# Attention stages interleaved with an MLP: two groups per pair, three MLP steps apart, on other PSUM banks

## The chip, the cores and the metric

One NeuronCore of a Trainium2 chip runs the whole program. The metric is the device time of one execution, in microseconds. TensorE does matrix products into PSUM banks; its matmul queue is called PE and its weight loads PEld. VectorE (DVE) and ScalarE (ACT) read PSUM, GpSimd (POOL) works on SBUF alone, and SyncE (SP) issues the transfers. Every engine runs its own instructions strictly in the order in which they are written, and they meet only at semaphores.

## The reference

Three layers follow one another: a gated linear attention, an MLP with layer norm, and a mixer whose second half is an MLP of the same shape. The batch is 4, there are 8 heads of 48, the sequence has 768 positions and the model width is 384.

```python
f = 1.0 / (1.0 + np.exp(-f_logit))
for t in range(S):
    state = f[:, :, t, :, None] * state + np.einsum('bhd,bhe->bhde', k[:, :, t], v[:, :, t])
    y[:, :, t] = np.einsum('bhd,bhde->bhe', q[:, :, t], state)
...
xn = (x - mu) / np.sqrt(var + 1e-06) * g_ln
x = x + np.maximum(xn @ w_ch1, 0.0) @ w_ch2
...
h = np.maximum(xt @ w_tok1, 0.0) @ w_tok2
u = x + h.transpose(0, 2, 1)
out = u + np.maximum(u @ m_ch1, 0.0) @ m_ch2
```

## The kernel before

**Units.** The recurrence is done in chunks of 128 positions. A *half* `n` is one batch and 384 positions (three chunks); there are 8 halves (`HALVES`). In each half the 8 heads are taken as 4 *pairs*; an *item* `m` (0 to 31) is one pair of one half, so items 4n to 4n+3 make up half n.

**One item, five stages on TensorE.** `keys` transposes the decayed keys into bank `ring[0]`; `score` multiplies keys by queries for both heads into `ring[1]` and `ring[2]`; `state` multiplies keys by values into `ring[1]`; `product` multiplies scores by values and adds the queries on the state, into `ring[0]`; `tile` transposes the result into `ring[2]`. Each stage has partners that stand at the same place of the other engines' lists. At `score` of item m, DVE masks both heads' scores (two operations) and then works ahead for item m+2: three scans (`decay`) and two of three reciprocals (`inverse`); ACT makes the gate (`gate`) of item m+2 and POOL its queries (`decay_queries`). At `state` DVE makes the running sums and the state, then the last reciprocal and the decayed keys of item m+2. At `keys` ACT copies the transposed keys (`k_tok`), at `product` it copies the result (`y_t`), at `tile` it copies into `x`.

**The MLP steps.** A half's first MLP is 12 steps (`NF`). Step f issues on TensorE, in this order: `up` of step f+1 (9 matmuls), the attention stages that the plan puts at this step, `down` of step f (9 matmuls), and at three of the steps `block_input`: three transposes of one third k of the next half's normalised input. The result of `up` is split by ACT (`hid_hi`) and DVE (`hid_lo`), that of `block_input` by ACT (`act_hi`) and DVE (`act_lo`). `up` of a half's first step needs all three thirds. The two banks `hid_banks` take `up` and `block_input` in turns. Statistics, normalisation and the three inputs of the next half are placed by four constants, `STATS_AT, NORM_AT, INPUT_AT, INPUT2_AT`: at steps 5, 6 and 7 to 9 in the first MLP.

**The order.** The stages of half 0 run first, on their own (the *opening*), with four weight pieces split between them (`stages(..., {2: 0, 5: 1, 9: 2, 13: 3})`: ACT makes `w_hi` and POOL `w_lo` behind the stage with that number). The stages of half n, 1 to 7, are spread by `stage_plan` as evenly as 20 stages go over 12 steps (6 steps for half 1) of the MLP of half n-1. `attention_stages` sets their order: keys, score, product of the item before, state, tile of the item before; the last product and tile of a half end its list. `load_item(m)` on SP waits for the product of item m-4 before it refills that buffer, and stands behind the weight loads of the opening, which wait for POOL.

Of the kernel before, what the change touches and what calls it, by code (L numbers as in the profile page):

```python
# [1 line left out]

# [11 lines left out]
P = 128  # L14
# [35 lines left out]

def attention_stages(n):
    out = []
    for m in range(n * PAIRS, (n + 1) * PAIRS):
        first = m == n * PAIRS
        out += [("keys", m), ("score", m)]
        out += [] if first else [("product", m - 1)]
        out += [("state", m)]
        out += [] if first else [("tile", m - 1)]  # L60
    return out + [("product", m), ("tile", m)]

def stage_plan():
    plan = {}
    for n in range(1, HALVES):
        begin = 0 if n == 1 else 12 * (n - 1) - 6
        steps = range(begin, 12 * (n - 1) + 6)
        stages = attention_stages(n)  # L70
        for i, s in enumerate(steps):
            plan.setdefault(s, []).extend(stages[len(stages) * i // len(steps):len(stages) * (i + 1) // len(steps)])
    return plan


PLAN = stage_plan()
STATS_AT, NORM_AT, INPUT_AT, INPUT2_AT = 5, 6, 7, 6

# [40 lines left out]
def build_program(nc, q_t, k_t, f_t, v_n, v_t, g_ln, w_ch1, w_ch2, w_tok1, w_tok2, m_ch1, m_ch2,  # L121
# [9 lines left out]
    with base:  # L131
# [114 lines left out]
            n = m // PAIRS  # L246
            return n // 2, n % 2, m % PAIRS, m % LR


        def products_before(m):  # L250
            return m if m % PAIRS == 0 else m - 1

        def wpiece(g):
            if g < 2 * KD or g >= 2 * KD + 2:
                a, c = (w_ch1, w_ch2) if g < 2 * KD else (m_ch1, m_ch2)
# [96 lines left out]
        @block.gpsimd  # L352
        def _(engine):
            po = Once(engine)

            def split_weight(r, g):
                _, hi, lo, _ = wpiece(g)
                po.wait_ge(s_whi, n_w(r, g))
                engine.tensor_tensor(lo, wstage(g), hi.bitcast(F32), ALU.subtract).then_inc(s_wlo)  # L359

            def decay_queries(m):
                i = m % LR
                po.wait_ge(s_decay, HC * (m + 1))
                po.wait_ge(s_kqv[i], 48 * (m // LR + 1))
                engine.tensor_tensor(qs[:, i, :], qs[:, i, :], fs[:, i, :], ALU.mult).then_inc(s_qd)  # L365

            def stages(at, extra=()):
                for s, what in enumerate(at):
                    if what[0] == "score" and what[1] + 2 < ITEMS:
                        decay_queries(what[1] + 2)  # L370
                    if s in extra:
                        split_weight(0, extra[s])

            def power(r, n):
                b, cs = n // 2, slice(n % 2 * HC, (n % 2 + 1) * HC)
                po.wait_ge(s_var, r * HALVES + n + 1)
                po.wait_ge(s_ones, 3)
                engine.tensor_tensor(rstd[:, b, cs], rstd[:, b, cs], half[:, cs], ALU.pow).then_inc(s_rstd)

            def block1(r):  # L380
                power(r, 0)
                for n in range(HALVES):
                    for f in range(NF):
                        if r == 0:
                            stages(PLAN.get(n * NF + f, ()))
                        if r == 0 and n == 0 and f in (1, 3):
                            split_weight(0, 4 + f // 2)
                        if n + 1 < HALVES and f == STATS_AT:
                            power(r, n + 1)
                        if n + 1 == HALVES and f == 0 and r == 0:  # L390
                            po.wait_ge(s_worst1, 1)
                            engine.partition_all_reduce(worst_all[:, :], worst1[:, :], P, RMAX).then_inc(s_worst_all)
                        if n + 1 == HALVES and f in (2, 5):
                            split_weight(r, 2 * KD + f // 3)
                for g in range(2 * KD + 2, PIECES):
                    split_weight(r, g)

            for dst, value in ((least[:, :], DECAY_MIN), (half[:, :], -0.5), (worst[:, :], 0.0)):
                engine.memset(dst, value).then_inc(s_ones)
            decay_queries(0)  # L400
            decay_queries(1)
            stages(attention_stages(0), {2: 0, 5: 1, 9: 2, 13: 3})
            block1(0)

            po.wait_ge(s_flag, 1)
            bad = engine.value_load(flag[0:1, 0:1], min_val=0, max_val=1)
            with engine.If(bad != 0):
                for g in range(2 * KD):
                    split_weight(1, g)
                block1(1)  # L410
# [3 lines left out]
        def _(engine):  # L414
# [20 lines left out]
            def stages(at, extra=()):  # L435
                for s, what in enumerate(at):
                    m = what[1]
                    i = m % LR
                    b, h, p, _ = item(m)
                    if what[0] == "keys":  # L440
                        chunks = HC - h
                        ac.wait_ge(s_keys_t, m + 1)
                        if m >= 2:
                            ac.wait_ge(s_kv, m - 1)
                        engine.activation(k_tok[:, m % 2, 0:chunks, :].rearrange("p c r -> p (c r)"),
                                          ring[0][:, 0:chunks * ROWS], ACT.Copy).then_inc(s_k_tok)
                    if what[0] == "score" and m + 2 < ITEMS:
                        gate(m + 2)
                    if what[0] == "product":
                        ac.wait_ge(s_y, m + 1)  # L450
                        if m >= 2:
                            ac.wait_ge(s_y_tok, m - 1)
                        engine.activation(y_t[:, m % 2, :], ring[0][0:ROWS, 0:HT], ACT.Copy).then_inc(s_y_t)
                    if what[0] == "tile":
                        src = ring[2][:, 0:HC * P].rearrange("p (c h w) -> p c h w", c=HC, h=2)[:, :, :, 0:D]
                        dst = x[:, b, h * HC:(h + 1) * HC, p * PW:(p + 1) * PW].rearrange("p c (h w) -> p c h w", h=2)
                        ac.wait_ge(s_y_tok, m + 1)
                        engine.activation(dst, src, ACT.Copy).then_inc(s_x)
                    if s in extra:
                        split_weight(0, extra[s])  # L460
# [82 lines left out]

            gate(0)
            gate(1)
            stages(attention_stages(0), {2: 0, 5: 1, 9: 2, 13: 3})
            body(0)

            ac.wait_ge(s_flag, 1)
# [9 lines left out]
        def _(engine):  # L559
# [24 lines left out]

            def states(m):
                b, h, p, i = item(m)
                chunks, g0, pb = HC - h, h * HC, ring[1]
                ve.wait_ge(s_kv, m + 1)
                if m:
                    ve.wait_ge(s_state, m)  # L590
# [203 lines left out]
            for c in range(HC):  # L794
                inverse(1, c)
            decay_keys(1)
            stages(attention_stages(0))
            body(0)

            ve.wait_ge(s_flag, 1)  # L800
# [7 lines left out]
        def _(engine):  # L808
            te = Once(engine)

            def stages(at):
                for what in at:
                    m = what[1]
                    b, h, p, i = item(m)
                    if what[0] == "keys":
                        chunks = HC - h
                        te.wait_ge(s_kd, m + 1)
                        te.wait_ge(s_const, 64)
                        if m:
                            te.wait_ge(s_y_t, products_before(m))  # L820
                        for c in range(chunks):
                            t = engine.transpose(ring[0][:, c * ROWS:(c + 1) * ROWS], ks[:, i, c * CH:(c + 1) * CH],
                                                 ident[0:ROWS, 0:ROWS])
# [1 line left out]
                    if what[0] == "score":  # L825
                        te.wait_ge(s_kd, m + 1)
                        te.wait_ge(s_qd, m + 1)
                        if m:
                            te.wait_ge(s_sums, n_sums(m - 1))
                            te.wait_ge(s_x, products_before(m))  # L830

                        for c in range(HC):
                            cols = slice(c * CH, (c + 1) * CH)
# [4 lines left out]
                    if what[0] == "state":  # L838
                        chunks = HC - h
                        te.wait_ge(s_k_tok, m + 1)  # L840
                        te.wait_ge(s_kqv[i], 48 * (m // LR + 1))
                        te.wait_ge(s_masked, 2 * m + 1)

                        for c in range(chunks):
                            for j, rows in enumerate((slice(0, ROW_B), slice(ROW_B, ROWS))):
                                t = engine.matmul(ring[1][rows, c * D:(c + 1) * D], k_tok[:, m % 2, c, rows],  # L846
                                                  vs[:, i, c, j * D:(j + 1) * D], start=True, stop=True)
                        t.then_inc(s_kv)
                    if what[0] == "product":
                        after = min(m + 2, (m // PAIRS + 1) * PAIRS)  # L850
                        te.wait_ge(s_k_tok, after)
                        te.wait_ge(s_masked, 2 * (m + 1))
                        for c in range(HC):
                            for j, (lo, hi) in enumerate(HEADS):
# [10 lines left out]
                                                      stop=c == HC - 1, skip_group_check=True)  # L865
                        t.then_inc(s_y)
                    if what[0] == "tile":
                        after = min(m + 2, (m // PAIRS + 1) * PAIRS)
                        te.wait_ge(s_y_t, m + 1)
                        te.wait_ge(s_masked, 2 * after)  # L870
                        for c in range(HC):
                            t = engine.transpose(ring[2][:, c * P:c * P + ROWS], y_t[:, m % 2, c * CH:(c + 1) * CH],  # L872
                                                 ident[0:ROWS, 0:ROWS])
                        t.then_inc(s_y_tok)

# [146 lines left out]
                                                  rows2[:, :], start=True, stop=True)  # L1022
                        m.then_inc(s_gpe)

            stages(attention_stages(0))
            body(0)

            te.wait_ge(s_flag, 1)
# [50 lines left out]
```

## Time and profile before

| | us |
|---|---|
| median of 3 runs | 880.97 (879.77 to 881.35) |
| the profiled execution | 879.1 |
| its span, first to last instruction | 877.3 |
| opening, up to the layer norm of half 0 | 0 to 57 |
| first MLP with attention between | 64 to 446 |
| token mixing | 495 to 560 |
| second MLP | 560 to 877 |
| PE busy over the span | 810.9 (92%) |

The profile was taken on one execution whose own time, 879.1, lies 1.9 below the median; its span leaves out what comes before the first and after the last instruction. The window view gives the busy time of each engine in a stretch, the timeline the instructions one by one with the idle time before them and its releaser in brackets.

### The profile page before, as it was taken

How to read it: one execution, taken by the hardware profiler on the slowest of the kernel's cores; microseconds unless marked ns; L12 is line 12 of the kernel's file. 1: busy time of each engine (PE TensorE's matmuls, PEld its weight loads, DVE VectorE, ACT ScalarE, POOL GpSimd, SP SyncE). 2: the span in 40 equal slices, each digit the busy share in tenths (PEclk: the TensorE clock that was granted, in tenths of full speed). 3: DMA queues.
4: the chain of work that ended last, by engine and by line, in shares of the span. 5: the costliest groups of instructions: out<-in, count | busy, mean ns of one | idle time of the engine just before them, and what ended most of it. 6: DMA issues, size and time to landing. Idle time of an engine off the chain costs nothing.

```text
span 877.3 us, 13070 instructions
## 1 busy us (share of the span) xinstructions
PE 810.9 (92%) x5472; PEld 765.8 (87%) x5472; DVE 427.2 (49%) x858; ACT 208.1 (24%) x415; POOL 89.1 (10%) x62
## 2 busy tenths in 40 slices
PE   2659999999999999999999788999999999999996
PEld 2438889898898988989899788899999999999996
DVE  6867686755767657674331666422222232222221
ACT  2313322222322223222223333112212121121210
POOL 2512200100001000000003333000000000000000
PEclk9999999999999999999999989999999999999999
DMA  7351312122121221230002130000000000000000
GB/s 199 107 160 31 92 32 62 31 62 61 31 63 31 61 62 31 61 104 1 1 1 72 40 105 0 1 1 28 1 28 1 28 28 1 28 1 28 1 28 31
DMA packets 34258, 38.01 MB, mean 43 GB/s; under 512 B 15249, under 2 KB 33169, under 8 KB 34193
## 3 DMA queue, kind: packets, MB, share of 16 engines
q1 hardware_dynamic: 34192, 37.11, 14.0%
q8 instruction: 45, 0.74, 0.4%
q14 instruction: 21, 0.16, 0.1%
HBM read 32.38 MB, written 4.72 MB: 42 GB/s over the span
## 4 chain that ended last, share of the span: by engine, by line
PE 86%; DVE 5%; issue 2%; DMA 2%; ACT 2%; POOL 1%; SPq 1%; DVEq 0%; POOLq 0%
PE bank L930 12%; PE bank L915 12%; PE bank L917 12%; PE bank L916 11%; PE bank L931 11%; PE bank L932 11%; DVE xs_lo L695 3%; PE bank L856 2%; PE bank L863 2%; PE bank L835 2%; PE bank L903 2%; PE bank L872 1%; PE bank L846 1%; DMA vs<-in_v_n 1%; DMA fs<-in_f_t 1%
## 5 line engine op out<-in xcount | busy, mean ns | idle before, releaser
L676 DVE SCALAR_TENSOR_TENSOR hid_lo<-bank,hid_hi 128x384 fp32r<-128x384 f32 x192 | 106.9, 557 | 336.9 <-ACT hid_hi L479 336.9
L930 PE MATMUL bank<-w_hi,hid_hi 128*128 128x384 f32 x576 | 200.2, 348 | 0.0
L479 ACT ACTIVATE hid_hi<-bank 128x384 fp32r<-128x384 f32 x192 | 94.3, 491 | 445.2 <-PE bank L917 445.2
L915 PE MATMUL bank<-act_hi,w_hi 128*128 128x384 f32 x576 | 197.3, 342 | 2.5 <-DVE act_lo L668 1.4
L917 PE MATMUL bank<-act_hi,w_lo 128*128 128x384 f32 x576 | 193.8, 336 | 0.0
L916 PE MATMUL bank<-act_lo,w_hi 128*128 128x384 f32 x576 | 193.3, 336 | 0.0
L932 PE MATMUL bank<-w_hi,hid_lo 128*128 128x384 f32 x576 | 192.8, 335 | 0.0
L931 PE MATMUL bank<-w_lo,hid_hi 128*128 128x384 f32 x576 | 192.7, 335 | 0.0
L930 PEld LDWEIGHTS bank<-w_hi,hid_hi 128*128 128x128 f32 x576 | 108.1, 188 | 6.4 <-issue 3.1
L915 PEld LDWEIGHTS bank<-act_hi,w_hi 128*128 128x128 f32 x576 | 108.9, 189 | 3.1 <-DVE act_lo L668 1.7
L916 PEld LDWEIGHTS bank<-act_lo,w_hi 128*128 128x128 f32 x576 | 108.9, 189 | 0.0
L917 PEld LDWEIGHTS bank<-act_hi,w_lo 128*128 128x128 f32 x576 | 108.7, 189 | 0.0
L931 PEld LDWEIGHTS bank<-w_lo,hid_hi 128*128 128x128 f32 x576 | 108.3, 188 | 0.0
L932 PEld LDWEIGHTS bank<-w_hi,hid_lo 128*128 128x128 f32 x576 | 108.1, 188 | 0.0
L576 DVE RECIPROCAL inv<-fs 112x128 f32<-112x128 f32 x96 | 85.6, 922 | 0.0
L365 POOL TENSOR_TENSOR qs<-qs,fs 112x384 f32<-112x384 f32 x32 | 32.3, 1008 | 245.2 <-DVE fs L568 230.0
L359 POOL TENSOR_TENSOR w_lo<-stage,w_hi 128x1536 fp32r<-128x1536 f32 x12 | 42.2, 3531 | 38.5 <-ACT w_hi L433 38.5
L835 PE MATMUL bank<-qs,ks 48*128 48x128 f32 x384 | 32.9, 308 | 8.4 <-DVE sums L599 8.4
L835 PEld LDWEIGHTS bank<-qs,ks 48*128 48x128 f32 x384 | 26.5, 204 | 14.3 <-POOL qs L365 6.2
L568 DVE TENSOR_TENSOR_SCAN fs<-fs,least 112x128 f32<-112x128 f32 x96 | 33.6, 407 | 10.7 <-ACT fs L420 10.6
L695 DVE TENSOR_TENSOR xs_lo<-x,xs_hi 128x384 fp32r<-128x384 f32 x24 | 31.5, 1330 | 9.8 <-ACT xs_hi L492 9.8
L619 DVE TENSOR_TENSOR scores<-bank,mask 128x384 f32<-128x384 f32 x64 | 32.6, 551 | 0.5
(65 smaller groups left out, 679.9 us busy)
## 6 DMA issues: line engine op xcount, KB each, us to landing
fs<-in_f_t SPq DMA_DIRECT2D x32, 168.0 KB, 2.4
ks<-in_k_t SPq DMA_DIRECT2D x32, 168.0 KB, 2.6
qs<-in_q_t SPq DMA_DIRECT2D x32, 168.0 KB, 3.0
vs<-in_v_n SPq DMA_DIRECT2D x32, 144.0 KB, 3.2
stage<-in_w_ch SPq DMA_DIRECT2D x6, 768.0 KB, 5.4
stage<-in_m_ch SPq DMA_DIRECT2D x6, 768.0 KB, 4.5
out<-o_sb SPq DMA_DIRECT2D x24, 192.0 KB, 2.0
stage<-in_w_tok SPq DMA_DIRECT2D x2, 768.0 KB, 6.6
```

Of the source, the lines that this page charges most:

```text
L359: engine.tensor_tensor(lo, wstage(g), hi.bitcast(F32), ALU.subtract).then_inc(s_wlo)
L479: engine.activation(hid_hi[:, t % HID, :], src[:, 0:HT], ACT.Relu).then_inc(s_hid_hi)
L576: engine.reciprocal(inv[:, m % 2, cols], fs[:, m % LR, cols]).then_inc(s_inv)
L676: engine.scalar_tensor_tensor(hid_lo[:, t % HID, :], src, 0.0, hid_hi[:, t % HID, :].bitcast(F32), ALU.max, ALU.subtract).then_inc(s_hid)
L695: engine.tensor_tensor(xs_lo[:, t % HC, :], x[:, b, c, :], xs_hi[:, t % HC, :].bitcast(F32), ALU.subtract).then_inc(s_xs)
L835: t = engine.matmul(ring[1 + j][:, cols], ks[lo:hi, i, cols], qs[lo:hi, i, cols], start=True, stop=True)
L915: engine.matmul(pb[:, 0:HT], w1_hi[:, k, cols], hi, start=k == 0, stop=False)
L916: engine.matmul(pb[:, 0:HT], w1_hi[:, k, cols], lo, start=False, stop=False)
L917: m = engine.matmul(pb[:, 0:HT], w1_lo[:, k, cols], hi, start=False, stop=k == KD - 1)
L930: engine.matmul(dst, hid_hi[:, i, cols], w2_hi[:, f, :], start=f == 0, stop=False)
L931: engine.matmul(dst, hid_hi[:, i, cols], w2_lo[:, f, :], start=False, stop=False)
L932: m = engine.matmul(dst, hid_lo[:, i, cols], w2_hi[:, f, :], start=False, stop=f == NF - 1)
```

## The change

The stages keep their work and get another order, other steps and other banks.

- `stage_plan` no longer spreads a list. Each item has two groups: first `product(m-1), score(m), keys(m)`, then `tile(m-1), state(m)`. From item 8 on the first group stands at step 3m-20 and the second at 3m-18, counted over all halves; items 4 to 7 go at steps 0 to 4. An item's product therefore always follows one item later, across the halves too.
- In the opening, `opening_stages` puts score ahead of keys.
- State goes to `ring[2]` and tile to `ring[1]`; the waits on TensorE are rewritten for that, with counts taken from the written order (`BEFORE`).
- Statistics, norm and inputs of the first MLP stand one step later: 6, 7, and 8 to 10.

```diff
-def attention_stages(n):
+def opening_stages():
     out = []
-    for m in range(n * PAIRS, (n + 1) * PAIRS):
-        first = m == n * PAIRS
-        out += [("keys", m), ("score", m)]
-        out += [] if first else [("product", m - 1)]
+    for m in range(PAIRS):
+        out += [("score", m), ("keys", m)]
+        out += [("product", m - 1)] if m else []
         out += [("state", m)]
-        out += [] if first else [("tile", m - 1)]
+        out += [("tile", m - 1)] if m else []
     return out + [("product", m), ("tile", m)]
...
 def stage_plan():
     plan = {}
-    for n in range(1, HALVES):
-        begin = 0 if n == 1 else 12 * (n - 1) - 6
-        steps = range(begin, 12 * (n - 1) + 6)
-        stages = attention_stages(n)
-        for i, s in enumerate(steps):
-            plan.setdefault(s, []).extend(stages[len(stages) * i // len(steps):len(stages) * (i + 1) // len(steps)])
+    for m in range(PAIRS, ITEMS + 1):
+        first, second = [], []
+        if m > PAIRS:
+            first.append(("product", m - 1))
+            second.append(("tile", m - 1))
+        if m < ITEMS:
+            first += [("score", m), ("keys", m)]
+            second.append(("state", m))
+        i = 2 * (m - PAIRS)
+        early = m < 2 * PAIRS
+        plan.setdefault(5 * i // 8 if early else 3 * m - 20, []).extend(first)
+        plan.setdefault(5 * (i + 1) // 8 if early else 3 * m - 18, []).extend(second)
     return plan
...
-STATS_AT, NORM_AT, INPUT_AT, INPUT2_AT = 5, 6, 7, 6
+BEFORE = stages_before()
+STATS_AT, NORM_AT, INPUT_AT, INPUT2_AT = 6, 7, 8, 6
...
-                        if m:
-                            te.wait_ge(s_y_t, products_before(m))
+                        te.wait_ge(s_k_tok, m)
+                        te.wait_ge(s_y_t, before["product"])
...
                         if m:
+                            te.wait_ge(s_masked, 2 * m)
                             te.wait_ge(s_sums, n_sums(m - 1))
-                            te.wait_ge(s_x, products_before(m))
+                        te.wait_ge(s_x, before["tile"])
...
-                        te.wait_ge(s_masked, 2 * m + 1)
+                        te.wait_ge(s_masked, 2 * (m + 1))
...
-                                t = engine.matmul(ring[1][rows, c * D:(c + 1) * D], k_tok[:, m % 2, c, rows],
+                                t = engine.matmul(ring[2][rows, c * D:(c + 1) * D], k_tok[:, m % 2, c, rows],
...
-                        after = min(m + 2, (m // PAIRS + 1) * PAIRS)
-                        te.wait_ge(s_k_tok, after)
+                        te.wait_ge(s_k_tok, before["keys"])
+                        te.wait_ge(s_y_t, m)
...
-                        after = min(m + 2, (m // PAIRS + 1) * PAIRS)
                         te.wait_ge(s_y_t, m + 1)
-                        te.wait_ge(s_masked, 2 * after)
+                        te.wait_ge(s_masked, 2 * before["score"] - 1)
+                        te.wait_ge(s_x, m)
...
-                            t = engine.transpose(ring[2][:, c * P:c * P + ROWS], y_t[:, m % 2, c * CH:(c + 1) * CH],
+                            t = engine.transpose(ring[1][:, c * P:c * P + ROWS], y_t[:, m % 2, c * CH:(c + 1) * CH],
```

What this moves is read best at three places. The first is TensorE at the end of a half, around the last of the three input transposes; in the program before (L903 is `block_input`, L915 to L917 are `up`, L930 to L932 `down`):

```order
L932 MATMUL bank<-w_hi,hid_lo 128x384
L903 MATMUL bank<-ident,norm 128x128 [waits s_act]
L903 MATMUL bank<-ident,norm 128x128 x2
L915 MATMUL bank<-act_hi,w_hi 128x384 [waits s_hid]
L916 MATMUL bank<-act_lo,w_hi 128x384
L917 MATMUL bank<-act_hi,w_lo 128x384
```

The same place of the changed program, in which L920, L932 to L934 and L947 to L949 are those three:

```order
L949 MATMUL bank<-w_hi,hid_lo 128x384
L920 MATMUL bank<-ident,norm 128x128 [waits s_act]
L920 MATMUL bank<-ident,norm 128x128 x2
L932 MATMUL bank<-act_hi,w_hi 128x384 [waits s_act,s_hid]
L933 MATMUL bank<-act_lo,w_hi 128x384
L934 MATMUL bank<-act_hi,w_lo 128x384
```

Before, the `up` behind the last transposes was that of the same half's last step; now it is the next half's first, which waits for `s_act`, the split of just those transposes.

The second is VectorE at the same place, with `act_lo` (L668 before, L683 after) of the last two thirds; before:

```order
L576 RECIPROCAL inv<-fs 112x128 [waits s_worst,s_kd,s_decay]
L576 RECIPROCAL inv<-fs 112x128 [waits s_decay]
L668 SCALAR_TENSOR_TENSOR act_lo<-bank,g_sb,act_hi 128x384 [waits s_act_hi]
L676 SCALAR_TENSOR_TENSOR hid_lo<-bank,hid_hi 128x384 [waits s_hid_hi]
L668 SCALAR_TENSOR_TENSOR act_lo<-bank,g_sb,act_hi 128x384 [waits s_act_hi]
```

And after:

```order
L634 TENSOR_TENSOR scores<-bank,mask 128x384 [waits s_y,s_score]
L634 TENSOR_TENSOR scores<-bank,mask 128x384
L583 SCALAR_TENSOR_TENSOR fs<-fs,least 112x128 [waits s_gate]
L583 SCALAR_TENSOR_TENSOR fs<-fs,least 112x128 x2
L591 RECIPROCAL inv<-fs 112x128 [waits s_worst,s_kd,s_decay]
L591 RECIPROCAL inv<-fs 112x128 [waits s_decay]
L683 SCALAR_TENSOR_TENSOR act_lo<-bank,g_sb,act_hi 128x384 [waits s_act_hi]
```

The last third's `act_lo` stood behind one `hid_lo`; now the masks, scans and two reciprocals of a score stage stand directly ahead of it.

The third is ScalarE in the opening, from the copy of item 2's keys on (L445 `k_tok`, L420 `gate`, L433 `w_hi`, L453 `y_t`, L458 `x`); before:

```order
L445 ACTIVATE k_tok<-bank 128x336 [waits s_kv,s_keys_t]
L420 ACTIVATE fs<-fs 112x384 [waits s_f0]
L433 ACTIVATE w_hi<-stage 128x1536 [waits s_stage0]
L453 ACTIVATE y_t<-bank 112x384 [waits s_y]
L458 ACTIVATE x<-bank 128x3x96 [waits s_y_tok]
L445 ACTIVATE k_tok<-bank 128x336 [waits s_kv,s_keys_t]
L433 ACTIVATE w_hi<-stage 128x1536 [waits s_stage1]
L420 ACTIVATE fs<-fs 112x384 [waits s_f1]
```

And after (L460, L435, L448, L468 and L473 in the same roles):

```order
L435 ACTIVATE fs<-fs 112x384 [waits s_f0]
L460 ACTIVATE k_tok<-bank 128x336 [waits s_kv,s_keys_t]
L448 ACTIVATE w_hi<-stage 128x1536 [waits s_stage0]
L468 ACTIVATE y_t<-bank 112x384 [waits s_y]
L473 ACTIVATE x<-bank 128x3x96 [waits s_y_tok]
L435 ACTIVATE fs<-fs 112x384 [waits s_f1]
L448 ACTIVATE w_hi<-stage 128x1536 [waits s_stage1]
L460 ACTIVATE k_tok<-bank 128x336 [waits s_kv,s_keys_t]
```

The gates of items 4 and 5 moved ahead of the key copies of items 2 and 3, and the second of them took a weight piece along. On POOL, likewise, the queries of item 5 moved ahead of the fourth weight piece, which before was worked directly behind the third.

## Rows read from the trace of the kernel before

**Rows 1.** The page: busy time, share of the span and instructions of each engine.

```profile
PE 810.9 (92%) x5472; PEld 765.8 (87%) x5472; DVE 427.2 (49%) x858; ACT 208.1 (24%) x415; POOL 89.1 (10%) x62
```

**Rows 2.** Windows: stretch, length, PE, PEld, DVE, ACT, POOL busy, clock, DMA.

```profile
64.00:115.00 51.00, 47.65 (x395) 42.95 (x396) 36.76 (x83) 15.18 (x32) 12.81 (x8) 1.00 0.19 54
115.00:446.00 331.00, 323.16 (x2522) 294.36 (x2521) 204.60 (x467) 82.91 (x184) 26.36 (x27) 1.00 0.16 46
```

**Rows 3.** Waits of PE from 115 to 446: total us, times, longest.

```profile
PE bank L846 <- DVE scores L619: 4.3, 5, 0.9
PE bank L872 <- ACT y_t L453: 3.5, 6, 0.6
```

**Rows 4.** Timeline of ACT in the opening: start, us, instruction, idle before.

```profile
39.76 0.45 ACT L445 ACTIVATE k_tok<-bank 128x336 f32<-128x336 f32 x1
40.10 1.47 ACT L433 ACTIVATE w_hi<-stage 128x1536 fp32r<-128x1536 f32 x1
47.72 0.52 ACT L420 ACTIVATE fs<-fs 112x384 f32<-112x384 f32 x1 [6.14 <-DMA fs<-in_f_t]
...
54.58 0.41 ACT L458 ACTIVATE x<-bank 128x288 f32<-128x288 f32 x1 [0.91 <-PE bank L872]
```

**Rows 5.** Timeline of DVE and of POOL in the opening, at item 2's state.

```profile
39.97 5.72 DVE L607 TENSOR_TENSOR state<-sums,fs 112x144 f32<-112x144 f32 x1
...
38.71 6.82 POOL L359 TENSOR_TENSOR w_lo<-stage,w_hi 128x1536 fp32r<-128x1536 f32 x2
```

**Rows 6.** Timeline of PE in the opening: state and product of item 3.

```profile
47.83 0.85 PE L846 MATMUL bank<-vs,k_tok 128*64 128x48 f32 x12 [0.99 <-DVE scores L619]
...
49.43 1.54 PE L856 MATMUL bank<-scores,vs 128*64 128x128 f32 x12
52.05 1.09 PE L863 MATMUL bank<-qs,state 48*48 48x128 f32 x8 [1.07 <-DVE state L607]
```

**Rows 7.** Timeline of DVE: a norm, then a score stage and the split behind it.

```profile
106.20 1.25 DVE L657 TENSOR_SCALAR norm<-x,stat,rstd 128x384 f32<-128x384 f32 x3
...
116.71 1.01 DVE L619 TENSOR_TENSOR scores<-bank,mask 128x384 f32<-128x384 f32 x2
117.64 1.05 DVE L568 TENSOR_TENSOR_SCAN fs<-fs,least 112x128 f32<-112x128 f32 x3
118.60 1.74 DVE L576 RECIPROCAL inv<-fs 112x128 f32<-112x128 f32 x2
120.26 0.52 DVE L668 SCALAR_TENSOR_TENSOR act_lo<-bank,g_sb,act_hi 128x384 fp32r<-128x384 f32 x1
```

**Rows 8.** Timeline of PE: keys, score, the first of nine matmuls of down, transposes.

```profile
114.36 0.45 PE L822 MATMUL bank<-ident,ks 112*128 112x112 f32 x3
114.74 0.94 PE L835 MATMUL bank<-qs,ks 48*128 48x128 f32 x12
115.61 0.45 PE L930 MATMUL bank<-w_hi,hid_hi 128*128 128x384 f32 x1
...
117.28 0.49 PE L903 MATMUL bank<-ident,norm 128*128 128x128 f32 x3
```

**Rows 9.** Chain that ended last, in order of time, where the second MLP begins.

```profile
561.76 0.56 PE bank L903 x3
562.34 0.50 ACT act_hi L470
562.87 0.57 DVE act_lo L671
563.48 0.44 PE bank L915
```

**Rows 10.** Windows in the token mixing and behind it, and the longest PE waits there.

```profile
504.00:508.00 4.00, 4.00 (x14) 4.00 (x14) 1.60 (x4) 1.05 (x3) 0.00 (x0) 0.50 0.54 187
...
560.00:564.00 4.00, 2.20 (x14) 1.46 (x13) 2.23 (x4) 1.47 (x3) 0.00 (x0) 1.00 0.00 0
...
PE bank L960 <- DVE xs_lo L695: 10.5, 4, 2.8
```

More of the change, by code:

```diff
@@ L1 @@
+import itertools
 from contextlib import ExitStack
@@ L66, in stage_plan, with stages_before @@
     plan = {}
-    for n in range(1, HALVES):
-        begin = 0 if n == 1 else 12 * (n - 1) - 6
-        steps = range(begin, 12 * (n - 1) + 6)
-        stages = attention_stages(n)
-        for i, s in enumerate(steps):
-            plan.setdefault(s, []).extend(stages[len(stages) * i // len(steps):len(stages) * (i + 1) // len(steps)])
+    for m in range(PAIRS, ITEMS + 1):
[10 more added lines that the diff above has]
+        plan.setdefault(5 * (i + 1) // 8 if early else 3 * m - 18, []).extend(second)
     return plan
 PLAN = stage_plan()
-STATS_AT, NORM_AT, INPUT_AT, INPUT2_AT = 5, 6, 7, 6
+def stages_before():
+    before, count = {}, dict.fromkeys(("keys", "score", "state", "product", "tile"), 0)
+    for what in itertools.chain(opening_stages(), *(PLAN[s] for s in sorted(PLAN))):
+        before[what] = dict(count)
+        count[what[0]] += 1
+    return before
+BEFORE = stages_before()
+STATS_AT, NORM_AT, INPUT_AT, INPUT2_AT = 6, 7, 8, 6
 def bank_uses():
@@ L247, in item @@
             return n // 2, n % 2, m % PAIRS, m % LR
-        def products_before(m):
-            return m if m % PAIRS == 0 else m - 1
         def wpiece(g):
@@ L401, in _ @@
             decay_queries(1)
-            stages(attention_stages(0), {2: 0, 5: 1, 9: 2, 13: 3})
+            stages(opening_stages(), {2: 0, 5: 1, 9: 2, 13: 3})
             block1(0)
@@ L454, in stages @@
                     if what[0] == "tile":
-                        src = ring[2][:, 0:HC * P].rearrange("p (c h w) -> p c h w", c=HC, h=2)[:, :, :, 0:D]
+                        src = ring[1][:, 0:HC * P].rearrange("p (c h w) -> p c h w", c=HC, h=2)[:, :, :, 0:D]
                         dst = x[:, b, h * HC:(h + 1) * HC, p * PW:(p + 1) * PW].rearrange("p c (h w) -> p c h w", h=2)
@@ L545, in _ @@
             gate(1)
-            stages(attention_stages(0), {2: 0, 5: 1, 9: 2, 13: 3})
+            stages(opening_stages(), {2: 0, 5: 1, 9: 2, 13: 3})
             body(0)
@@ L586, in states @@
                 b, h, p, i = item(m)
-                chunks, g0, pb = HC - h, h * HC, ring[1]
+                chunks, g0, pb = HC - h, h * HC, ring[2]
                 ve.wait_ge(s_kv, m + 1)
@@ L796, in _ @@
             decay_keys(1)
-            stages(attention_stages(0))
+            stages(opening_stages())
             body(0)
@@ L814, in stages @@
                     b, h, p, i = item(m)
+                    before = BEFORE[what]
                     if what[0] == "keys":
@@ L1023, in recurrent @@
                         m.then_inc(s_gpe)
-            stages(attention_stages(0))
+            stages(opening_stages())
             body(0)
```

## The prediction, made before the result was known

> **What bounds the kernel now.** I read the page's busy times first: TensorE works in 810.9 of 877.3 us of the span, every other engine in under half [rows 1]. So a change of order can give or take only what TensorE idles, or the clock at which it works. Then I read the windows, to see where it idles. In the stretch that the change rearranges, from 115 to 446 us, it is busy for 323.16 of 331.0, so 7.84 us are lost there in six halves; in the 51 us before that, in which half 0's MLP runs with half 1's attention, 3.35 us [rows 2]. The view of its waits names the 7.8: 4.3 for the score masks, ahead of state, and 3.5 for the copy of the result, ahead of tile [rows 3]. Both are stages that stand directly behind the stage they need. The opening, up to 57 us, is another matter: there is no MLP to hide anything, and a transfer, ScalarE's list and POOL's weight pieces hand the time on to one another [rows 4, 5].
>
> **What goes.** In the new plan every stage needs results of another group, with at least one up and one down between, some 3 us of matmuls. Masks end 1 us after the score and the copy of a product takes half a microsecond, so I take both waits [rows 3] as gone: **-7.8**. At best the PE also gains by fewer switches between MLP and stages (a half has 8 groups in place of 11 or 12 places); no row prices that alone, so I set it at 0, with -3 as the far end, half a microsecond a half. The bank swap by itself moves no work; the added waits (masks of the item before, x of the item before, keys copy) are for things done a group earlier, so 0. In the first six steps, where items 4 to 7 are packed closer than later and two weight pieces still run on POOL, state again follows its own masks at steps 0 and 1 and two products meet their states late. Replayed it loses about what it lost before: **+0.5**, from -1.5 to +2; the 3.35 us of that stretch [rows 2] are the size of it.
>
> **What the later inputs cost.** This is the largest term. Inputs stand at steps 8, 9 and 10 in place of 7 to 9. Before, a full up and down stood between the last transposes and the next half's first up, and no wait shows there. Now that up is the very next instruction on TensorE, and it waits for the split of those transposes; behind it are queued down of step 11 and all the rest. Where the second MLP begins, this chain runs with nothing in its way [rows 9]: transposes at 561.76, ACT 562.34, DVE 562.87, first matmul 563.48, so 1.72 us from the transposes to the up. Three transposes alone take the queue 0.26 us, so 1.5 us are lost.
>
> At six of the seven half boundaries DVE isn't free, since step 10 also holds a first group (3m-20 is 10 for m = 10, and so on to m = 30). Its `act_lo` stands behind that score's masks, scans and reciprocals. On DVE these take 120.26 - 116.71 = 3.55 us [rows 7]. From the end of the score's issue: the masks start about 0.12 later (0.94 of the score less its 0.87 of issue [rows 8], and 0.05 of semaphore), `act_lo` starts at 3.67 and with its 0.52 and another 0.1 the up can go at 4.3. TensorE meanwhile has keys (114.74 - 114.36 = 0.38), down (117.28 - 115.61 = 1.67) and the transposes (0.26): 2.3 us [rows 8]. It waits **2.0 us**. For the last of the six (m = 30) there is no item 32 to work ahead for, so only the masks run and 1.5 is left; the seventh boundary has no stages, 1.5 again. Sum: 5 x 2.0 + 2 x 1.5 = **+13.0**. Bounds: 7 x 1.5 = 10.5 and 7 x 2.3 = 16.
>
> A smaller wait of the same kind: at step 7 the norm (1.25 [rows 7]) stands behind a score's 3.55 on DVE, and `hid_lo` of the up of step 9 behind both; the up of step 10 needs its bank. DVE needs 0.12 + 3.55 + 1.25 + 0.5 + 0.1 = 5.5 us, and the statistics of step 6 make it some 0.4 late; TensorE has keys, down, up, down and transposes, 0.38 + 1.67 + 1.6 + 1.67 + 0.26 = 5.6. It waits 0.3 in six halves: **+1.8** (0 to 4).
>
> **What the clock adds.** In the token mixing PE waits four times for 2.4 to 2.8 us, 10.5 in all, and soon after the granted clock stands at 0.50 (1.2 of 2.4 GHz), as from 504 to 508; in the waits of some 1.5 us behind 560 it stays at 1.00 [rows 10]. The new waits of 2.0 lie between. At 0.50, 14 matmuls filled 4 us; at nine in 1.67 [rows 8] they take 2.6, so a fall costs 1.4. I take three falls in the five long waits: **+4.2**, from 0 to seven falls, 10.
>
> **The opening.** ScalarE's list now has the gate of item 5 and the fourth `w_hi` ahead of the copy of item 3's keys. That copy ran at 39.76; the gate ran at 47.72, when its transfer had landed [rows 4], and the transfer is issued behind a weight load that waits for POOL, which the change does not hasten. So gate 47.7 to 48.2, `w_hi` 1.47 to 49.7, keys 50.1. Behind the copy wait product 2 and state 3 on TensorE. Product 2 takes what product 3 takes, 1.54 + 1.09, to 52.7; from state 3's start to product 3's it was 49.43 - 47.83 = 1.6 [rows 6], so product 3 starts at 54.3. From there to the last copy into x it was 54.58 - 49.43 = 5.15 with 1.07 waited for the state [rows 4, 6]; that wait is covered now, so x is done 4.1 later, at 58.4 in place of 54.6: **+3.8**. Nothing later takes this back, since the first up waits for statistics, norm and split of just that tile. Bounds: -3.0 (next sentences) and +6, if the gate of item 4, which in the same way moved ahead of item 2's keys, adds its own delay.
>
> There is a case for the opposite sign. DVE's state of item 2 took 5.72 us and ended at 45.69, just behind POOL's two weight pieces, which ended at 45.53; POOL's order now puts the queries of item 5 between those two [rows 5], so that state would be released after the first of them, some 3 us sooner. If state 2 is what held the opening back, it ends 3 us earlier. The Trainium skill, page "SBUF — State Buffer", section "SBUF: two separate sides", gives the rule: a GpSimd operation and a VectorE operation with two SBUF inputs exclude each other for a whole instruction. The trace agrees (0.16 us from POOL's end to the state's). By that rule alone the opening would be -3 in place of +3.8; I hold with the later keys, since product 2 needs them whatever state 2 does.
>
> **The sum.** -7.8 + 0.5 + 13.0 + 1.8 + 4.2 + 3.8 = **+15.5 us**. Against the profiled execution's 879.1 that is 894.6; the median of the runs lies 1.9 above that execution, so I forecast **896.5**, slower.
>
> **Rivals.**
> 1. The clock holds: waits of 2.0 behave like those of 1.5. The sum loses 4.2: 892.3. For it speaks that such a wait comes once in some 57 us of steady work; against it that 2.4 was enough.
> 2. The opening is released by POOL, -3 in place of +3.8: 889.7. For it speaks the row of 5.72 us, against it the place of the keys' copy.
> 3. The change doesn't do what it says: the 7.8 of waits come back at the new places (a group meets results that are a step too young), or the clock falls at every boundary. 7.8 more: 904.3.
> 4. Faster than before: the boundary is covered. Were the last split as early as before, no wait of 2.0 and no fall would come, and 896.5 - 13.0 - 4.2 = 879.3; with the opening at -3 it is 872.5. The point of decision: with the opening at -3 and no fall, the other terms make -8.5, so the seven waits must average under about 0.95 us each to show as faster. With free engines it was 1.5 [rows 9], and TensorE has no other instruction to take meanwhile, so I give this little.
>
> **How the numbers follow.** Forecast, with one to five falls: 0.58. Rival 1: 0.16. Rival 2: 0.09. Rival 3: 0.10. Rival 4: 0.07. The range leaves out the outer part of rival 3 and rival 4: 886 to 907. The low end is rival 2 with part of the switch gain; the high end is the forecast with the upper bounds of boundary (+3) and clock (+6), and holds rival 3. A measurement of this kernel tells 0.2%, 1.8 us, from no change: faster by more than that 0.05 (most of rival 4), within it 0.03, slower 0.92.
>
> **What would show it.** Right: on PE, a wait of 1.5 to 2.1 us for `act_lo` at the first `up` of each of the seven halves after the first, with DVE's reciprocals directly ahead of `act_lo` in five of them; the waits for masks ahead of state and for the copy ahead of tile gone from 120 us on; clock slices under 1.00 within the first MLP; the last copy into x of the opening near 58.4, and ScalarE's gate of item 5 waiting for its transfer with the keys' copy behind it. Wrong: no wait at those ups, or one under 1 us; an opening that ends before 55; new waits at product or score in steady state, which would mean that the groups stand too close.

## The result and the profile after

The changed kernel takes **893.6 us** (median of 4 runs, 892.06 to 895.14) against 880.37 of the kernel before, run beside it: a ratio of 1.0145, 95% interval 1.0124 to 1.0167. The prediction was 896.5 in a range of 886 to 907, slower. By the medians the change costs 13.2 us, where the sum had +15.5. The profiled execution after has 894.94, with a span of 893.1, so 15.8 more than before's; that this is so near the sum is partly luck, since the parts differ, and some errors cancel.

The windows of the kernel after, to be read beside [rows 2] (columns as there):

```profile
64.00:115.00 51.00, 43.77 (x362) 38.33 (x363) 37.52 (x75) 15.65 (x31) 11.90 (x7) 0.91 0.20 55
115.00:446.00 331.00, 319.83 (x2485) 294.81 (x2485) 205.52 (x466) 81.48 (x179) 26.37 (x27) 0.98 0.16 46
```

PE is busier than its work in such a row when its clock is low: 319.83 us of work here hold 37 instructions fewer than before. The mean clock of 0.98 says that part of the stretch ran at the lower level. The 0.91 of the first row is no loss against [rows 2]: the first 18 matmuls of up took 5.17 us here and 5.02 before, at some 0.52 us each to begin with in both. The view of PE's waits from 130 to 470 us, which answers to [rows 3], has one row left:

```profile
PE bank L932 <- DVE act_lo L683: 12.6, 7, 2.0
```

The masks and the copies of [rows 3] are gone. In their place stand the seven half boundaries, in PE's timeline (start, length, instruction, idle before it and its releaser; the first, third, fourth and sixth of the seven):

```profile
138.08 0.52 PE L932 MATMUL bank<-act_hi,w_hi 128*128 128x384 f32 x1 [1.92 <-DVE act_lo L683]
...
252.28 0.41 PE L932 MATMUL bank<-act_hi,w_hi 128*128 128x384 f32 x1 [1.92 <-DVE act_lo L683]
...
307.81 0.41 PE L932 MATMUL bank<-act_hi,w_hi 128*128 128x384 f32 x1 [2.00 <-DVE act_lo L683]
...
419.84 0.41 PE L932 MATMUL bank<-act_hi,w_hi 128*128 128x384 f32 x1 [1.42 <-DVE act_lo L683]
```

Five waits are 1.92 to 2.00, the last two 1.42. DVE around the third of them, masks to split, is what [rows 7] led one to expect:

```profile
248.06 1.02 DVE L634 TENSOR_TENSOR scores<-bank,mask 128x384 f32<-128x384 f32 x2 [1.17 <-PE bank L852]
249.00 1.04 DVE L583 TENSOR_TENSOR_SCAN fs<-fs,least 112x128 f32<-112x128 f32 x3
249.97 1.74 DVE L591 RECIPROCAL inv<-fs 112x128 f32<-112x128 f32 x2
251.62 0.52 DVE L683 SCALAR_TENSOR_TENSOR act_lo<-bank,g_sb,act_hi 128x384 fp32r<-128x384 f32 x1
```

The clock fell behind three of the five long waits (around 139, 197 and 310 us) and behind neither short one. A window behind the fourth boundary:

```profile
309.00:312.00 3.00, 3.00 (x11) 3.00 (x10) 1.02 (x2) 0.49 (x1) 0.00 (x0) 0.50 0.00 0
```

Start to start, the half from 252.28 to 307.81, with no fall at its beginning, takes 55.53; the halves around it, with one, take 57.1. A fall costs 1.6.

The opening, ACT's rows that answer to [rows 4]:

```profile
17.56 0.52 ACT L435 ACTIVATE fs<-fs 112x384 f32<-112x384 f32 x1 [9.98 <-DMA fs<-in_f_t]
...
49.80 0.52 ACT L435 ACTIVATE fs<-fs 112x384 f32<-112x384 f32 x1 [6.36 <-DMA fs<-in_f_t]
50.23 1.47 ACT L448 ACTIVATE w_hi<-stage 128x1536 fp32r<-128x1536 f32 x1
51.61 0.43 ACT L460 ACTIVATE k_tok<-bank 128x336 f32<-128x336 f32 x1
...
60.15 0.41 ACT L473 ACTIVATE x<-bank 128x288 f32<-128x288 f32 x1 [0.91 <-PE bank L889]
```

Gate, weight piece, keys' copy, in the order foreseen, and the last copy into x begins at 60.15 in place of 54.58. The gate of item 2, behind which the whole opening is lined up, came at 17.56; before it came at 15.97, with the transfers issued in the same order up to there.

Where the 15.8 us went, by the first matmul of each part: opening +5.6 (the first up starts at 69.30, before at 63.73), first MLP +8.8, token mixing -0.3, second MLP 0.0, and 1.7 from the last issue of an output transfer to the end of the span, where no instruction of the change stands. That last piece isn't the change's: from the start of the last matmul to the end of the span it is 6.6 to 7.0 us in eight of this study's twelve traces and 8.1 to 8.7 in the other four, the kernel after among them.

### The profile page after: what moved, and what is told of

It reads as the page before. It is cut to its first block, busy times and chain, and to the rows that moved or that the text cites. A ratio compares the mean times of both kernels' runs of the same rounds, so it can differ in the third digit from the quotient of the medians.

```text
span 893.1 us, 13077 instructions
## 1 busy us (share of the span) xinstructions
PE 813.6 (91%) x5472; PEld 772.8 (87%) x5472; DVE 427.8 (48%) x858; ACT 208.0 (23%) x415; POOL 89.1 (10%) x62
## 4 chain that ended last, share of the span: by engine, by line
PE 85%; DVE 7%; DMA 2%; ACT 2%; issue 1%; POOL 1%; SPq 1%; DVEq 0%
PE bank L932 12%; PE bank L947 12%; PE bank L934 11%; PE bank L933 11%; PE bank L949 11%; PE bank L948 11%; PE bank L852 3%; PE bank L873 3%; PE bank L880 3%; DMA fs<-in_f_t 2%; DVE xs_lo L710 2%; PE bank L920 2%; DVE inv L591 1%; PE bank L863 1%; PE bank L889 1%
## 5 line engine op out<-in xcount | busy, mean ns | idle before, releaser
L932 PE MATMUL bank<-act_hi,w_hi 128*128 128x384 f32 x576 | 198.3, 344 | 15.1 <-DVE act_lo L683 14.0
L947 PE MATMUL bank<-w_hi,hid_hi 128*128 128x384 f32 x576 | 199.3, 346 | 0.0
L934 PE MATMUL bank<-act_hi,w_lo 128*128 128x384 f32 x576 | 194.8, 338 | 0.0
L949 PE MATMUL bank<-w_hi,hid_lo 128*128 128x384 f32 x576 | 193.7, 336 | 0.0
L932 PEld LDWEIGHTS bank<-act_hi,w_hi 128*128 128x128 f32 x576 | 109.1, 189 | 17.8 <-issue 14.1
L947 PEld LDWEIGHTS bank<-w_hi,hid_hi 128*128 128x128 f32 x576 | 109.2, 190 | 1.6 <-issue 0.2
L934 PEld LDWEIGHTS bank<-act_hi,w_lo 128*128 128x128 f32 x576 | 109.4, 190 | 0.0
L949 PEld LDWEIGHTS bank<-w_hi,hid_lo 128*128 128x128 f32 x576 | 109.0, 189 | 0.0
L873 PE MATMUL bank<-scores,vs 128*48 128x128 f32 (+1 forms) x384 | 30.5, 298 | 14.5 <-ACT k_tok L460 14.5
L873 PEld LDWEIGHTS bank<-scores,vs 128*48 128x48 f32 (+1 forms) x384 | 22.2, 139 | 22.2 <-ACT k_tok L460 15.4
```

The costliest lines, as they stand in the source:

```text
L873: engine.matmul(ring[0][lo:lo + vhi - vlo, c * CH:(c + 1) * CH], vs[:, i, c, vlo:vhi], scores[:, (2 * m + j) % AR, c, :], start=c == 0, st ...
L932: engine.matmul(pb[:, 0:HT], w1_hi[:, k, cols], hi, start=k == 0, stop=False)
L934: m = engine.matmul(pb[:, 0:HT], w1_lo[:, k, cols], hi, start=False, stop=k == KD - 1)
L947: engine.matmul(dst, hid_hi[:, i, cols], w2_hi[:, f, :], start=f == 0, stop=False)
L949: m = engine.matmul(dst, hid_lo[:, i, cols], w2_hi[:, f, :], start=False, stop=f == NF - 1)
```

## The experiments

**The late inputs alone.** The kernel before, with one line changed:

```diff
-STATS_AT, NORM_AT, INPUT_AT, INPUT2_AT = 5, 6, 7, 6
+STATS_AT, NORM_AT, INPUT_AT, INPUT2_AT = 6, 7, 8, 6
```

> The kernel before, with statistics, norm and inputs of the first MLP one step later (6, 7, 8 to 10) and nothing else changed. Theory (the inputs' new step alone makes the wait at the half boundary): the first up of each later half waits 1.4 to 2.0 us for act_lo at all seven boundaries. No score's reciprocals stand ahead of act_lo there, so about 1.65 lost at each: 11.6 us more than before, about 892, with no or few falls of the clock. Rival (the boundary wait comes from the new grouping of stages, with DVE busy at step 10, and the late inputs alone are covered): within 2 us of the kernel before, about 880 to 882.

893.37 us, ratio 1.0144 (1.0121 to 1.0167): this line alone costs as much as the whole change. Its profile keeps both waits of [rows 3] and adds a third row:

```profile
PE bank L915 <- DVE act_lo L668: 10.3, 7, 1.5
PE bank L846 <- DVE scores L619: 4.3, 5, 0.9
PE bank L872 <- ACT y_t L453: 3.5, 6, 0.6
```

Seven waits of 1.4 to 1.5, no fall of the clock behind any of them, 12.4 us. The changed kernel costs no more with longer waits, falls of the clock and a longer opening besides, so the new plan must gain something by itself, which the run with both repairs shows below; and the rival, that only the regrouped stages make the boundary wait, falls.

**Down ahead of the next half's up.** In the changed kernel, on TensorE alone:

```diff
+                        late = f == NF - 1 and n + 1 < HALVES
+                        if late:
+                            down(r, n * NF + f)
                         if (t := n * NF + f + 1) < HALVES * NF:
                             up(r, t)
                         if r == 0:
                             stages(PLAN.get(n * NF + f, ()))
-                        down(r, n * NF + f)
+                        if not late:
+                            down(r, n * NF + f)
```

> The changed kernel, with one swap on TensorE: at the last step of each half but the last, down of that step is issued ahead of the next half's first up. Theory (the wait is lost because the instruction behind the last transposes is the one that needs them): the 1.67 us of down cover most of it, so the five long waits shrink from about 2.0 to 0.3, the two short ones vanish, no fall of the clock is left. Seven times 1.6 and three falls of 1.5 come back: 16 us, so about 878. Rival (the wait moves on: down waits for its hidden split or for the accumulators, or the falls come from other gaps): 888 to 893, with new waits at down in the rows.

878.69, ratio 0.9972 (0.9955 to 0.9989). PE's waits from 130 to 470:

```profile
PE bank L932 <- DVE act_lo L683: 1.4, 5, 0.3
PE bank L947 <- DVE x L705: 0.2, 1, 0.2
```

Of 12.6 us of waits 1.4 are left, no fall remains at a boundary, and the 15 us given back are most of the boundary's price. The new wait at down (0.2) is small, so the rival falls.

**The split ahead of the work ahead.** In the changed kernel, on VectorE alone, at step 10:

```diff
+                        if between:
+                            between()
                         if ahead:
                             decay(ahead)
                             inverse(ahead, 0)
                             inverse(ahead, 1)
```

`between` is `block_input` of the last third, which is then left out behind the stages.

> The changed kernel, with one move on VectorE: at step 10 the split of the last input third stands behind the masks and ahead of the scans and reciprocals for the item two later. Theory (of the long waits, 1.4 is the bare chain from transposes over ACT and DVE, and 0.5 to 0.6 is DVE's work ahead): five waits go from 1.9 to 2.0 down to 1.4, as the two others are now, which gives 2.8 us, and with them most or all of the three falls of the clock, up to 4.7 more: 886 to 891. Rival (the length of the waits doesn't decide on the falls): falls stay at two or three and it is 890 to 891. Rival (DVE isn't what the long waits wait for): no change, 893.

886.53, ratio 1.0063 (1.0041 to 1.0084), 7.1 below the changed kernel.

```profile
PE bank L935 <- DVE act_lo L685: 9.9, 7, 1.4
```

All seven waits are 1.4 now, and no fall is left in the first MLP. Five waits that are 0.5 to 0.6 shorter make 2.5 to 3, three falls of 1.6 make 4.8; together 7.3 to 7.8, measured 7.1. That separates the two parts of the long wait, and it shows that here half a microsecond less idle went with no fall of the clock.

**The opening in its old order.** In the changed kernel:

```diff
-        out += [("score", m), ("keys", m)]
+        out += [("keys", m), ("score", m)]
```

> The changed kernel, with the opening's stages in the old order (keys ahead of score), with the old places of gates and weight pieces that follow from it; banks and plan stay changed. Theory (the opening's loss is that order): the last copy into x of the opening goes back to about 55 us, 4 to 5.5 us sooner, so 888 to 890. Rival (the loss comes from the banks and the added waits): the opening stays at 59 to 60.5 and the time at 893.

889.1, ratio 1.0107 (1.008 to 1.0134). The last copy into x begins at 54.26, against 60.15; 1.4 of these 5.9 us are the gate of item 2, which came at 16.15 in place of 17.56, and 4.5 the order. Banks and waits cost the opening nothing.

**Both repairs.**

> The changed kernel with both repairs: down of a half's last step ahead of the next half's first up, and the opening's stages in the old order. Theory (boundary and opening are separate losses and the plan itself gains): the opening ends near 55, the waits at the boundary stay at 0.3 or less, no fall of the clock within the first MLP, and the sum of both gains against the changed kernel, 15 and 4.5 us, holds: about 874, 6 to 7 us faster than the kernel before. Rival (the opening's gain is taken back, since the first steps then wait for transfers or weight pieces): 877 to 879, as with the boundary repaired alone.

874.84, ratio 0.9928 (0.9909 to 0.9947), as the sum of both: two separate losses, and a plan that gains. The changed plan with its inputs at the old steps was not run, so the two are taken apart by the late inputs alone and by the repairs.

**Which queue holds the opening.** On ScalarE, in the opening alone, the gate moves behind the keys' copy, and the fourth weight piece with it:

```diff
                                           ring[0][:, 0:chunks * ROWS], ACT.Copy).then_inc(s_k_tok)
+                        if opening:
+                            gate(m + 2)
-                    if what[0] == "score" and m + 2 < ITEMS:
+                    if what[0] == "score" and m + 2 < ITEMS and not opening:
```

> The changed kernel, with one move on ScalarE in the opening alone: the gate of the item two later, and the fourth weight piece, stand behind the copy of the keys. TensorE keeps score ahead of keys, POOL its new order. Theory (the opening's loss is the keys' copy waiting behind a gate whose transfer hasn't landed): the copies of items 2 and 3 come at about 32 and 43 in place of 38.6 and 51.6, and the opening ends at 55 to 57, limited now by item 3's state, which waits for POOL's fourth piece; 889 to 891. Rival (the loss comes from the score's place ahead of keys on TensorE, or from POOL's order): the opening stays at 59 to 60.5, 893.

The time was missed: 893.26, ratio 1.014 (1.0118 to 1.0162), no gain that can be told. The keys' copies did come early, at 32.23 and 44.77, but the last copy into x came at 58.77, not at 55 to 57. For item 3's state on DVE, and POOL's fourth weight piece, read:

```profile
53.90 2.28 DVE L624 TENSOR_TENSOR state<-sums,fs 112x144 f32<-112x144 f32 x1
...
52.58 3.43 POOL L374 TENSOR_TENSOR w_lo<-stage,w_hi 128x1536 fp32r<-128x1536 f32 x1
```

The state ends at 56.18, 0.17 behind POOL's fourth piece (56.01); in the kernel after, where the keys came late, it took 0.31. So there are two queues, and three runs on the down-first kernel take them apart. To compare openings, I count from the gate of item 2 to the last copy into x, since that gate's landing varies from run to run: 38.61 us in the kernel before (15.97 to 54.58), 42.10 in the down-first kernel. Traces with one and the same opening differ in this, too: five with the old order have 37.70 to 38.96, three with the changed order 41.41 to 42.59, and the run just shown 41.20.

> Down-first kernel (the changed kernel with down ahead of the next half's up), with ScalarE's and POOL's orders of the opening put back and TensorE's left: ScalarE copies keys ahead of the gate and makes the fourth weight piece before both, POOL works the fourth piece directly behind the third. Theory (the opening's loss is two queues, each enough by itself: keys' copy behind a gate on ScalarE, item 3's state behind POOL's fourth piece): counted from the gate of item 2, which lands at 16 to 17.6, the last copy into x comes 38 to 39 us later, as in the kernel before (38.6), in place of 42.1; about 875. Rival (the loss is score ahead of keys on TensorE): 41 to 42, 878 to 879.

ScalarE's and POOL's orders back, TensorE's new: 38.82 us from gate to copy; 875.97, ratio 0.9953 (0.9935 to 0.9971). Score ahead of keys on TensorE costs nothing.

> Down-first kernel with ScalarE's order of the opening put back alone (keys' copy ahead of the gate). Theory of two queues: POOL's fourth piece, still behind the queries of item 5, holds item 3's state until about 56, so the last copy into x stays 41 to 41.5 us after the gate of item 2 and the time within 1 us of the down-first kernel, 878 to 879. Rival (ScalarE's order is all): 38 to 39, about 875.

41.04 from gate to copy, with the state again held by POOL (2.27). The time, 875.6, ratio 0.9942 (0.9921 to 0.9964), is 3 below what this opening explains, with runs from 872.98 to 877.76 and 877.8 for the profiled execution; why the others are faster stays open.

> Down-first kernel with POOL's order of the opening put back alone (fourth weight piece directly behind the third). Theory of two queues: the copy of item 3's keys still waits behind the gate of item 5 and a weight piece, so the last copy into x stays 41.5 to 42.5 us after the gate of item 2, 878 to 880. Rival (POOL's order is all): 38 to 39, about 875.

41.84; 879.63, ratio 0.9988 (0.9976 to 1.0). By the traces either queue by itself holds the opening 2.4 to 3.2 us, and both must be put back. The times alone wouldn't show it: the interval of the run with both orders back overlaps that of the down-first kernel (0.9955 to 0.9989).

**The first steps.** With both repairs, `split_weight` of the sixth piece moved from step 3 to step 5:

```diff
-                        if r == 0 and n == 0 and f in (1, 3):
-                            split_weight(0, 4 + f // 2)
+                        if r == 0 and n == 0 and f in (1, 5):
+                            split_weight(0, 4 + f // 4)
```

> Both repairs (down first, old opening), and the sixth weight piece made at step 5 of the first MLP in place of step 3. Theory (in the first steps, TensorE's waits for a state come from VectorE's state held up by POOL's weight pieces): of the three waits for state, 0.99, 0.55 and 1.86, the last, with the piece from 97.07 to 100.5 beside it, falls to under 1.0; 1 us faster than with both repairs, about 873.8. Rival (those waits come from the close packing of items 4 to 7 alone): the wait stays at 1.8 and the time at 874.8.

871.93, ratio 0.991 (0.989 to 0.993), the fastest kernel of this study. PE's third wait for a state, with both repairs and then with the piece moved as well:

```profile
100.68 0.86 PE L880 MATMUL bank<-qs,state 48*48 48x128 f32 x12 [1.86 <-DVE state L622]
```

```profile
99.04 0.86 PE L880 MATMUL bank<-qs,state 48*48 48x128 f32 x12 [0.56 <-DVE state L622]
```

1.3 us of PE's wait are accounted for; the medians differ by 2.9. The two profiled executions differ by 3.1: 0.4 in the opening, 1.0 in the first MLP, as forecast, and 1.7 in the token mixing, which takes 71.8 to 72.2 us in seven of the twelve traces and 73.2 to 73.8 in the other five, and holds nothing of this change. That wait of 1.86 stands in nine traces. In four of them the clock fell behind it, as here with the old opening alone, where it ended at 99.02:

```profile
101.00:104.00 3.00, 3.00 (x12) 3.00 (x11) 3.00 (x7) 0.45 (x1) 1.00 (x1) 0.50 0.76 217
```

In the down-first kernels the first half took 0.7 to 0.9 us longer where it fell. So the shorter wait may also spare some executions a fall; whether this is the rest of the 2.9 isn't shown.

## Why the prediction was right, point by point

The idle times of [rows 3] are short of what such a wait costs, so I count from one start to the next. Before, a score took 1.80 us in place of 0.87 where a mask wait followed, and a product's second part 1.45 in place of 0.79 where a copy wait did; for the mask wait:

```profile
219.29 0.94 PE L835 MATMUL bank<-qs,ks 48*128 48x128 f32 x12
221.09 0.52 PE L846 MATMUL bank<-vs,k_tok 128*64 128x48 f32 x12 [0.86 <-DVE scores L619]
```

So a mask wait cost 0.93 us and a copy wait 0.66.

- **What goes, -7.8: right.** No mask or copy wait is left from 130 us on. Counted from start to start it is -9.5, with a sixth mask wait, at 110.34, that lies ahead of the stretch of [rows 3].
- **The boundary, +13.0: right in cause, place, number and size.** Five waits of 1.92 to 2.00 and two of 1.42 against 2.0 and 1.5. PE's loss from start to start is a little more, 2.16 to 2.24 and 1.66: at the long ones keys to down took 0.27 and not 0.38, at the short ones the up came 1.91 behind the transposes and not 1.72 [rows 9]. In all 14.3. The inputs alone, the down-first run and the split-first run each show a part of it by itself.
- **The clock, +4.2: right.** Three falls of five, at 1.6 each, 4.7.
- **The step-9 wait, +1.8: wrong, it is next to nothing.** DVE's `hid_lo` behind the norm ended at 239.43 (row at 238.88, 0.55 long), 0.05 before the up that needs it. That up started 0.31 behind the transposes, in place of 0.24; by hand both sides came to 5.5 and 5.6, and the 0.4 that I added for the statistics was covered.
- **Switches, 0 with -3 as the far end: 0 was too little, the far end holds.** The half without a fall takes 55.53; before, halves took 55.37, of which the waits cost 0.93 + 0.66 = 1.59. With 2.24 lost at the boundary at its end that leaves 55.37 - 1.59 + 2.24 - 55.53 = 0.5 gained a half. The down-first kernel's half, 53.90 (191.64 to 245.54, first up to first up) with 0.4 lost at its boundary, gives 0.3. In six halves that is 1.7 to 2.9. The price for which I had seen no row can be read from start to start: nine matmuls of up or down take 1.56 us in their quickest places and 1.65 to 1.74 in the others, and 10 of a half's 24 such blocks are quick now, against 3 before. That makes 0.7 a half; a part is taken back, as the tile stages take 0.38 in place of 0.28.
- **The first steps, +0.5: too small, +2.2.** PE's waits there are 0.98, 0.32, 0.96, 0.56 and 1.86, 4.7 in all, against 2.5 before without the start of the first up. I had named the two weight pieces and not priced what they do: each holds DVE's state on its way to a product. Moving one took 1.3 away.
- **The opening, +3.8: right in size, half right in cause.** From gate to copy it lost 42.59 - 38.61 = 4.0; the other 1.6 of the profiled execution came with the gate of item 2. The keys' copy behind the gate was the first holder, as forecast: it came 34.05 behind the gate of item 2, by the prediction 34.1. Behind it stood POOL's fourth piece, which I had only as an argument for a gain: DVE's state of item 2 was in fact released sooner, 1.06 us long against 5.72 [rows 5], and it brought nothing, since the same piece lay ready to hold item 3's state as soon as the keys came early.
- **The rival "the boundary is covered"** didn't occur, but names the repair: with down ahead of the up it is covered, and the kernel is faster than before. The sum's other parts, -7.8 and the switches, come through only then.

So, from start to start, 14.3 + 4.7 - 9.5 + 2.2 less 1.7 to 2.9 for the switches makes 8.8 to 10.0 for the first MLP, measured 8.8. The step-9 wait, the switches and the low price of the old waits put some 5 to 6 us too much in the sum; too little for boundary, first steps and opening, and the last transfers of the profiled execution, made up for them. The mechanism and the largest term were right; that the sum came within 0.3 of the profiled difference is luck.

## What to carry to other kernels

When a block of work is shifted by a step, look at what stands directly behind its last piece on the busiest engine: here a slot that had been one step from its user became the one just before it, and one constant cost 12 us. The cheap repair is to put an instruction that needs nothing of that piece in between. Where an operation is late, look for a second holder behind the first before pricing the first one's removal; putting back ScalarE's order alone showed a second queue with the same few microseconds.

## What the hardware showed unexpectedly

- Half a microsecond of idle time on TensorE told on its granted clock. Of fifteen waits of 1.92 to 2.00 at half boundaries (five each in the kernel after, with the old opening alone and with the gate behind the keys) eight were followed by a fall to 0.50, the level of 1.2 GHz; of nine waits of 1.86 in the first steps, four; of twenty waits of 1.4 to 1.5 at boundaries (seven each with the inputs late alone and with the split first, two in each of the other three) none. Which of the long ones are hit stays open.
- The landing of item 2's first transfer in the opening varied from 15.97 to 17.57 us between programs whose issues up to there are the same, and the whole opening moves with it: comparing ends of openings needs that subtracted.
- VectorE's state, 0.26 to 0.31 us alone, ended 0.11 to 0.17 us behind POOL's weight piece wherever it was held up beside one. The Trainium skill, page "SBUF — State Buffer", section "SBUF: two separate sides", has the rule: of a VectorE operation with two SBUF inputs and a GpSimd operation that reads SBUF, the one that starts first keeps the other out for its whole instruction. The trace agrees in that the state ends just behind the piece; here it cost VectorE up to 5.4 us (5.72 against 0.31) and TensorE 1.3 (the run with the sixth piece moved).
